# Other start addresses for four activation tiles and four input tiles of the second layer

**Trace summary.** One profiled execution on the slowest core, in us unless ns is written; L12 is line 12 of the kernel. 1 busy time (PEld: TensorE's weight loads), 2 busy tenths in 40 slices (PEclk: granted clock), 3 DMA queues, 4 the chain that ended last, 5 costly groups with the idle time before them and its releaser, 6 DMA issues.

```text
span 957.4 us, 19243 instructions
## 1 busy us (share of the span) xinstructions
PE 937.7 (98%) x7944; PEld 861.9 (90%) x7944; DVE 504.4 (53%) x996; ACT 279.6 (29%) x707; POOL 140.9 (15%) x167
## 2 busy tenths in 40 slices
PE   4899999999999999999999999999999999999998
PEld 3899999999999999999999999998999998999897
DVE  8899777545466765444324245444444444444443
ACT  4566444322233433332134321111111111111111
POOL 7876010000011000000036430000000000000000
PEclk7899999999999999999999999999999999999999
DMA  9763323211122213110232320010100100100000
GB/s 270 240 199 105 104 81 108 78 48 41 41 70 84 90 66 92 54 34 2 75 128 100 120 72 1 12 55 1 66 0 1 66 2 0 66 1 1 34 1 34
DMA packets 31077, 63.24 MB, mean 66 GB/s; under 512 B 3344, under 2 KB 13584, under 8 KB 30992
## 3 DMA queue, kind: packets, MB, share of 16 engines
q1 hardware_dynamic: 30992, 62.02, 20.2%
HBM read 52.57 MB, written 9.44 MB: 65 GB/s over the span
## 4 chain that ended last, share of the span: by engine, by line
PE 95%; DVE 1%; DMA 1%; ACT 1%; SPq 1%; issue 0%; POOL 0%; DVEq 0%; ACTq 0%
PE ps L1092 53%; PE ps L1137 21%; PE ps L1120 16%; PE ps L1040 2%; PE ps L976 1%; DMA vsrc_early<-vsrc 1%; PE ps L986 1%; PE ps L1053 1%; PE ps L1024 1%; DVE h_lo L914 1%; SPq L369 0%; PE ps L1101 0%; ACT turned_early L604 0%; SPq L362 0%; ACT turned_one L604 0%
## 5 line engine op out<-in xcount | busy, mean ns | idle before, releaser
L674 ACT CAST h_hi<-hidden 128x384 fp32r<-128x384 f32 (+2 forms) x168 | 86.2, 513 | 426.0 <-DVE hidden L947 335.7
L1092 PE MATMUL ps<-x_hi,w_hi 128*128 128x432 f32 (+1 forms) x573 | 199.0, 347 | 0.0
L1092 PE MATMUL ps<-x_hi,w_lo 128*128 128x432 f32 (+1 forms) x573 | 193.2, 337 | 0.0
L1092 PE MATMUL ps<-x_lo,w_hi 128*128 128x432 f32 (+1 forms) x573 | 193.0, 337 | 0.0
L914 DVE TENSOR_TENSOR h_lo<-hidden,h_hi 128x384 fp32r<-128x384 f32 (+2 forms) x168 | 108.7, 647 | 72.3 <-ACT h_hi L674 72.3
L945 DVE TENSOR_SCALAR gated<-ps,alpha_sb 128x384 f32<-128x384 f32 x96 | 59.3, 618 | 165.3 <-PE ps L1092 165.3
L1137 PE MATMUL ps<-w_hi,h_hi 128*128 128x512 f32 x288 | 113.8, 395 | 0.4 <-DVE h_lo L914 0.4
L1137 PE MATMUL ps<-w_lo,h_hi 128*128 128x512 f32 x288 | 113.7, 395 | 0.0
L1137 PE MATMUL ps<-w_hi,h_lo 128*128 128x512 f32 x288 | 113.5, 394 | 0.0
L1092 PEld LDWEIGHTS ps<-x_hi,w_hi 128*128 128x128 f32 x573 | 107.9, 188 | 5.2 <-issue 0.2
L1092 PEld LDWEIGHTS ps<-x_lo,w_hi 128*128 128x128 f32 x573 | 107.9, 188 | 2.9
(11 more groups left out here) (140 smaller groups left out, 1431.8 us busy)
## 6 DMA issues: line engine op xcount, KB each, us to landing
w_home<-w SPq DMA_DIRECT2D x68, 256.0 KB, 3.8
qk<-qk SPq DMA_DIRECT2D x30, 436.0 KB, 3.7
vsrc_one<-vsrc SPq DMA_DIRECT2D x58, 144.0 KB
vwin<-vwin SPq DMA_DIRECT2D x30, 192.0 KB, 2.4
x_raw<-y_t SPq DMA_DIRECT2D x6, 768.0 KB, 5.5
out<-y_sb SPq DMA_DIRECT2D x5, 768.0 KB, 4.0
y_t<-y_sb SPq DMA_DIRECT2D x4, 864.0 KB, 4.6
y_t<-y_sb SPq DMA_DIRECT2D x2, 576.0 KB, 4.0
```

What stands on the lines that cost most here:

```text
L674: nc.scalar.copy(h_hi[r][:, 0:width], hidden[r][:, 0:width]).then_inc(h_hi_ready, 1)
L1092: mm = nc.tensor.matmul(out_ps, w[:, piece, 128 * k:128 * k + 128], x_parts[low][:, k, :], start=(k == 0 and n == 0), stop=(k == KC - 1 an ...
```

**Starting point.**

- median of three runs: 958.58 us (957.58 to 960.65)
- profiled execution: 959.2 us, span 957.4 us
- granted TensorE clock: 0.989 of full speed
- PE (matmul) busy: 937.7 us, 98% of the span, 7944 instructions
- PEld (weight load) busy: 861.9 us, 90%
- DVE / ACT / POOL busy: 504.4 / 279.6 / 140.9 us
- chain that ended last: PE 95%: `products` (L1092) 53%, `outputs2` (L1137) 21%, `outputs` (L1120) 16%

**Task.**

```python
# attention: softmax(q k^T) v on keys averaged by four, plus a band of +-3 keys
x = attention(q, k, v)                         # (2304, 512)
g = x @ w_gate                                 # layer 1, d_ff 1536
x = (g * sigmoid(g) * (x @ w_val)) @ w_out     # (2304, 512)
h = x @ w_in                                   # layer 2, d_ff 2048
out = (max(h, 0) + alpha * min(h, 0)) @ w_out2
```

**Change tried.** The four tiles of the activation's halves get homes of 448 columns in place of 432 (1,792 bytes in each partition in place of 1,728). An unused tile of 16 columns (64 bytes) is put ahead of the odd copy of the second layer's input, and one of 48 columns (192 bytes) ahead of the even copy. Counted from the start of `w_hi`, the four `h` tiles began 0, 192, 128 and 64 bytes past a multiple of 256 bytes, and now all begin on one; the odd input tiles began on one and the even ones 128 bytes past one, and now all begin 64 bytes past one. Tiles that lie between are moved on by 256 bytes. Instructions, their order, shapes and waits are untouched.

```diff
+H_HOME = 448
...
         with ExitStack() as second_x:
+            sb("odd_start", [128, 16], where=second_x)
             x2_hi_odd = sb("x2_hi_odd", [128, KC, TB2], F32R, where=second_x)
             x2_lo_odd = sb("x2_lo_odd", [128, KC, TB2], F32R, where=second_x)
         sb("x_space", [128, 2 * KC * RING])
-        h_hi = [sb(f"h_hi{r}", [128, WIDEST], F32R) for r in range(2)]
-        h_lo = [sb(f"h_lo{r}", [128, WIDEST], F32R) for r in range(2)]
+        h_hi = [sb(f"h_hi{r}", [128, H_HOME], F32R) for r in range(2)]
+        h_lo = [sb(f"h_lo{r}", [128, H_HOME], F32R) for r in range(2)]
...
+        sb("even_start", [128, 48])
         x2_hi = [sb("x2_hi_even", [128, KC, TB2], F32R), x2_hi_odd]
         x2_lo = [sb("x2_lo_even", [128, KC, TB2], F32R), x2_lo_odd]
```

**Outcome.** Faster: a run takes 0.75% less time than it did.

| | before | after |
|---|---|---|
| median of four runs | 958.64 us (957.58 to 960.65) | 951.66 us (951.03 to 952.57) |
| ratio, 95% interval | | 0.9925 (0.9906 to 0.9945) |
| profiled execution, span | 959.2, 957.4 us | 952.2, 950.4 us |
| granted TensorE clock | 0.989 | 1.000 |
| PE busy, DVE busy, ACT busy | 937.7, 504.4, 279.6 us | 930.7, 504.5, 279.5 us |

The kernel is 7.0 us faster: 0.75%, and clear of noise. No engine has other work; PE is busy for 7.0 us less, with the same 7,944 matmuls, and is still 98% of its span. So single matmuls have become cheaper. The first question is which.

A forecast was written before the change was run, and what follows sets the result against it. The prediction took the rate at which TensorE takes matmuls as the bound (PE busy 98% of the span). With nothing removed or added, and at most 1 us either way from the second layer, it expected 958.3 us, range 953 to 961.5.

The forecast's parts named there:

- possible carriers of such a cost: VectorE and ScalarE work off the path, which a tile's start in SBUF might lengthen, as it might a matmul; no size given.
- the trace shows none: No cost follows the address: second-layer steps of 21 matmuls take 4.20 us on even input tiles, 4.21 on odd.
- layer 1's input ring: Layer 1: quarters lie 192 bytes further on each time; six matmuls across two take 1.19 us, 198 ns each.
- 0.00 to 0.01 us each: Second layer: difference per step over 96 steps, at most 1 us either way.
- some 17 ns later than its columns need: Start of each matmul: 177 ns against 160 for 384 columns at 2.4 GHz, possibly partly a clash between tiles.
- 2 ns on 4,700 large matmuls: Way to faster, if agreeing starts end a clash: about 9 us, time near 949; faster by over 0.3% had chance 0.22.

**Why the prediction was wrong.**

The prediction was no change, 958.3 us with a range of 953 to 961.5. The kernel took 951.66 us.

**What was right.** The kernel is bound by the rate at which TensorE takes matmuls, nothing is removed, and only a cost of the start address could move the time. VectorE and ScalarE, which the prediction named beside the matmuls as possible carriers of such a cost, are none: their busy times did not change (504.4 and 504.5 us, 279.6 and 279.5 us), and with their work on the second layer's activation cut to 32 of 384 columns, the kernel before took 958.47 us in one run, and its matmuls followed each other as before.

**The step that failed** was "the trace shows none", no cost that follows the address. It rested on sums over the places that the kernel already had. A step of the second layer is twelve 384-column matmuls, the products, and nine 512-column ones, the outputs. The steps took 4.20 us on the even input tiles (128 bytes past the weights) and 4.21 on the odd ones (0 bytes), the outputs 2.09 and 2.08 us on the two pairs of h tiles, and layer 1's input ring, whose quarters start at four different places, gave nothing that stood out. That such sums agree shows that these places cost about the same, not that they cost nothing. None of the input's places was the 64 bytes that the change goes to, and of the four h tiles only one was at 0. With the h tiles aligned, a step takes 4.19 us with the input where the weights start, 4.16 us at 128 bytes, 4.20 at 96, 4.16 at 192, and 4.13 only at 64. The outputs could not show it either: before, each group of nine read h_hi and h_lo tiles with different starts (0 and 128 bytes, or 192 and 64), so both groups were mixed, and they ran at 231 to 234 ns, where aligned tiles give 228.1.

The trace of the kernel before did show a cost that follows the address, one level below the step. The seventh product of a step and the first output after it, in an even and in an odd block:

```profile
704.38 0.34 PE L1092 MATMUL ps<-x_hi_even,w_hi 128*128 128x384 f32 x1
...
705.44 0.39 PE L1137 MATMUL ps<-w_hi,h_hi 128*128 128x512 f32 x1
...
771.61 0.33 PE L1092 MATMUL ps<-x_hi_odd,w_hi 128*128 128x384 f32 x1
...
772.64 0.39 PE L1137 MATMUL ps<-w_hi,h_hi 128*128 128x512 f32 x1
```

The last six products take 1.06 us on the even tiles and 1.03 on the odd ones, 176 against 173.3 ns each over all steps. The first six of a step in the odd blocks (177.8 against 176.0 ns) and the outputs there (233.2 against 231.8) are dearer, and hide it in the sum.

**The term that was mis-sized** follows: 96 steps at "0.00 to 0.01 us each" are really 96 steps at 4.20 - 4.13 = 0.07 us, or 6.7 us; the second layer as a whole went from 406.2 to 399.6 us. Layer 1, which the sum left out, gained 0.9 us.

**The hint that was passed over** stood in the prediction itself: each matmul started some 17 ns later than its columns need. It allowed 2 ns on 4,700 large matmuls (the trace has 4,608), about 949 us, as a way to faster. That this lies near the measured time is partly luck, as no row gave the 2 ns. In the second layer it was 2.4 ns on 1,152 products (175.8 to 173.4) and 4.4 ns on 864 outputs (232.5 to 228.1), 2.8 and 3.8 us in all; the 2,592 large matmuls of layer 1 gave 0.9 us together, some 0.3 ns each.

**The main cause**, then: how the tiles that TensorE reads start against each other, in bytes modulo 256, sets part of the time from one matmul to the next. The change brings the second layer to the best pair of places that was tried, 64 bytes past the weights for the input and 0 for h, and a step of 21 matmuls from 4.20 to 4.13 us. These runs show it:
- With everything in SBUF moved on by 64 bytes, so that all distances stay and all places on a grid of 256 bytes change, the second layer's step stayed at 4.13 us (952.65 us in one run). It is the distance that counts.
- With h aligned and the input moved from 64 to 96 bytes past the weights, and nothing else changed, the kernel took 959.02 us, ratio 1.0002 to the kernel before. All of the gain hangs on the place.
- With the h tiles agreeing with each other but 64 bytes past the weights, it took 956.47 us, and with all of them where the weights start, the input too, 957.16 us. It is not agreement as such.

That 256 bytes is a period shows for h: in the changed kernel the two pairs of h tiles begin 1,792 bytes, seven times 256, apart, and their steps take the same 4.133 us. For the input it shows with both copies 192 bytes past the weights: by the order of the tiles in SBUF the two then differ by 256 bytes modulo 512, and both give steps of 4.160 us. A period of 128 is ruled out: with h aligned, the input at 128 bytes gave 4.16 us and at 0 gave 4.19.

Both halves of the change are needed: the h homes alone gave a ratio of 0.9969, the paddings ahead of the input alone 0.9971, both 0.9925. Layer 1's 0.9 us came with the h homes: from the 1,500th matmul (at 103.9 us before) to the second layer's first, the kernel before took 443.7 us, the one with the h homes alone 442.7, and the one with the paddings alone 443.9.

**Two facts that blur the simple reading.** First, the cost has a memory, and for the outputs it is as large as what the change gave them. With h where the weights start, so that the two operands of every output begin alike, the outputs took 226.7, 228.1, 228.3, 231.2 and 230.9 ns for an input at 192, 64, 128, 0 and 96 bytes, though the input is no operand of theirs. With the input at 64 or 128 bytes they settle at 226.7 ns after two or three outputs, at 192 from the first on, at 0 and 96 within no group of nine. In the same way the products on an input at 0 settle at the 173.3 ns that they have at 64; what is dearer at 0 is the first six of each step, 177.7 against 173.5 ns, and the outputs. These readings fit a picture in which the distance within one matmul fixes where a group settles and what came before decides what it pays until then; that picture was not tested.

Second, the best distance is not the same for both groups: the 384-column products are on average cheapest at 64 bytes, while the 512-column outputs at this same distance (weights 64 bytes past h) took 233 ns each, against 228.1 at 0. The two groups differ in columns and in which tile stands, and no run separates the two. Why a distance suits one group and not the other, and what in TensorE's reading of the two operands carries over from matmul to matmul, stays open; no experiment looked into it. It also stays open whether layer 1 has a good place for its 432 columns: its ring at 64 bytes gave 952.14 us, h at 64 bytes there 951.99 us, both as the change; other places were not tried.

The Trainium skill, "SBUF — State Buffer", section "SBUF: two separate sides", says that TensorE never waits on another engine for SBUF. By that, the runs with VectorE and ScalarE nearly silent agree: 251 matmuls in 50 us, 252 with them at work. Its table under "A bandwidth-pool intuition that's wrong" gives the weight load a second, independent read port. The runs here show that the time of a pair of load and matmul depends on how the two tiles lie against each other, 173.4 against 176.8 ns by where the input starts alone; by what path, they don't show.

The same skill's "TensorE: Matmul & The Clock Gate", section "Back-to-back issue gap", gives columns over 2.4 GHz plus 2.5 ns for an isolated matmul, and says that pairs of load and matmul in a real kernel are spaced otherwise, 131 ns apart at 512 columns. The traces agree with neither for these float32r pairs: the best mean was 226.7 ns where 512 columns at 2.4 GHz are 213.3, and 173.1 where 384 are 160, so 13 ns more and not 2.5.

**What to carry to other kernels.**

Where TensorE is the bound and has no idle time, read the distance from start to start of one shape, subtract the columns at the granted clock, and see whether the rest varies by position or by tile: a rest that wanders by several ns (distances of 172 to 185 ns for the 384-column products here before, with the odd blocks settling at 173 and the even ones not) says that the layout costs something. Then try starts as a small table, each role of operand against the other in grains of 32 or 64 bytes, and judge by the step in the trace, where 0.03 us of 4.2 can be seen while the kernel's time needs several runs for it. Two places of equal cost prove nothing about a third, and equal sums of a step can hide unequal positions. A place found for one group of matmuls must be tried anew for another.

**What the runs showed that was not expected.**

- Over the steps of the second layer the pattern of starts repeats to about a nanosecond where the h tiles are aligned (after the change, products 177, 176, 173, 169, 170, 176 ns and then six of 173), whatever VectorE and ScalarE do; before the change it alternates with the two pairs of h tiles. That makes so small a cost measurable in one profile.
- 32 bytes more at the start of one operand took the kernel from 951.66 to 959.02 us.
- The cheapest outputs (226.7 ns) and the cheapest products (173.1 ns) came with different layouts: x2 at 192 bytes, and h at 192 bytes. Together they would give a step of 12 x 173.1 + 9 x 226.7 = 4,118 ns, an estimate, 15 ns less than the change or about 1.5 us in all; no layout that was run has both, and as each group's cost hangs on the other's place, none may have.
